# Top-k attention and a mish MLP on one core: where the splits of queries, keys and w_out stand in a slot

**Profiler page.** One profiled execution on the slowest core, in us unless ns is written; L12 is line 12 of the kernel. 1 busy time (PEld: TensorE's weight loads), 2 busy tenths in 40 slices (PEclk: granted clock), 3 DMA queues, 4 the chain that ended last, 5 costly groups with the idle time before them and its releaser, 6 DMA issues.

```text
span 838.8 us, 16813 instructions
## 1 busy us (share of the span) xinstructions
PE 748.3 (89%) x6352; PEld 664.9 (79%) x6352; DVE 701.7 (84%) x1513; ACT 551.3 (66%) x994; POOL 548.8 (65%) x679
## 2 busy tenths in 40 slices
PE   2456878978999999899999999978999999999998
PEld 2346767868888888888888888977888888888896
DVE  5988999967899999898999999958989999997000
ACT  3566685764868685868685868674767676868330
POOL 3678657576667676687676767657576767668233
PEclk9999998989999999999999999989999999999999
DMA  7412000011110000111100000010020000000000
GB/s 243 174 54 107 7 8 12 12 48 36 49 39 18 11 17 11 31 36 48 39 31 11 18 11 18 19 48 7 9 75 9 20 18 10 20 2 14 1 14 25
DMA packets 27857, 28.87 MB, mean 34 GB/s; under 512 B 2432, under 2 KB 20864, under 8 KB 27264
## 3 DMA queue, kind: packets, MB, share of 16 engines
q1 hardware_dynamic: 27776, 27.80, 10.3%
HBM read 23.07 MB, written 4.72 MB: 33 GB/s over the span
## 4 chain that ended last, share of the span: by engine, by line
PE 52%; POOL 25%; ACT 10%; issue 6%; DVE 4%; DMA 2%; ACTq 0%; POOLq 0%
PE ps_u L328 18%; PE ps_y L341 15%; PE ps_s L275 8%; POOL g_lo L550 8%; PE ps_o L312 5%; PE ps_s L289 5%; POOL p_sb L564 5%; POOL g_hi L548 3%; ACT p_sb L410 3%; POOL p_sb L575 2%; POOL w_lo L539 2%; POOL k_lo L528 2%; DVE left L507 2%; DVE top L515 2%; ACT g_raw L444 2%
## 5 line engine op out<-in xcount | busy, mean ns | idle before, releaser
L515 DVE MAX8 top<-left 128x8 f32<-128x576 f32 x432 | 304.1, 746 | 0.0
L328 PE MATMUL ps_u<-xT,win 128*128 128x128 f32 x2304 | 282.0, 282 | 2.1 <-ACT xT L427 2.1
L328 PEld LDWEIGHTS ps_u<-xT,win 128*128 128x128 f32 x2304 | 270.3, 196 | 12.9 <-issue 10.1
L564 POOL TENSOR_TENSOR p_sb<-x_sb,p_sb 128x576 f32<-128x576 f32 x144 | 201.5, 1421 | 68.5 <-ACT p_sb L402 68.5
L507 DVE MATCH_REPLACE8 left<-top,left 128x576 f32<-128x576 f32 x288 | 211.8, 743 | 0.0
L394 ACT ACTIVATE x_sb<-ps_s 128x576 f32<-128x576 f32 x144 | 85.9, 648 | 139.4 <-PE ps_s L275 139.4
L419 ACT ACTIVATE pT<-ps_s 128x640 f32<-128x640 f32 x144 | 92.9, 696 | 63.5 <-PE ps_s L289 63.5
L341 PE MATMUL ps_y<-w_hi,g_hi 128*128 128x512 f32 x288 | 118.5, 412 | 0.7 <-ACT y_sb L450 0.7
L341 PE MATMUL ps_y<-w_hi,g_lo 128*128 128x512 f32 x288 | 112.6, 391 | 0.0
L341 PE MATMUL ps_y<-w_lo,g_hi 128*128 128x512 f32 x288 | 112.3, 390 | 0.0
L402 ACT ACTIVATE p_sb<-x_sb,limit 128x576 f32<-128x576 f32 x144 | 103.6, 773 | 13.0 <-POOL limit L555 13.0
(11 more groups left out here) (38 smaller groups left out, 741.5 us busy)
## 6 DMA issues: line engine op xcount, KB each, us to landing
k_raw<-k_in SPq DMA_DIRECT2D x16, 288.0 KB, 3.3
q_raw<-q_in SPq DMA_DIRECT2D x64, 64.0 KB, 1.8
v_sb<-v_in SPq DMA_DIRECT2D x16, 256.0 KB, 3.1
win<-w_in SPq DMA_DIRECT2D x4, 1024.0 KB, 10.4
g_raw<-w_out SPq DMA_DIRECT2D x8, 512.0 KB, 4.8
y_out<-y_sb SPq DMA_DIRECT2D x16, 256.0 KB, 2.0
q_raw<-q_in SPq DMA_DIRECT2D x8, 128.0 KB, 2.0
v_sb<-v_in SPq DMA_DIRECT2D x16, 32.0 KB, 3.1
```

The source lines that it names most:

```text
L328: mm = pe.matmul(ps_u[:, n % 2, i, :], win[:, k, P * f:P * f + P], xT[:, k, :], start=(k == 0), stop=(k == KC - 1), skip_group_check=True)
L515: dve.max(best[:, t, EIGHT * r + EIGHT:EIGHT * r + 2 * EIGHT], left[:, t, :]).then_inc(found, 1)
L564: pool.tensor_tensor(p, x_sb[:, s % XS, t, :], p, ALU.subtract).then_inc(arg_ready, 1)
```

**Old kernel.**

| | before |
|---|---|
| median of 3 | 839.52 us |
| the profiled execution, its own time | 840.6 us |
| its span | 838.8 us |
| TensorE matmul busy | 748.3 us (89%) |
| VectorE busy | 701.7 us (84%) |
| ScalarE busy | 551.3 us (66%) |
| GpSimd busy | 548.8 us (65%) |
| mean granted TensorE clock | 0.98 |

**Task.**

```python
# q, k, v: (4, 8, 576, 64) fp32; w_in: (512, 2048); w_out: (2048, 512)
scores = (q @ k.transpose(0, 1, 3, 2)) / np.sqrt(64)
kth = np.partition(scores, -32, axis=-1)[..., -32:-31]
scores = np.where(scores >= kth, scores, -1e9)
attn = np.exp(scores - scores.max(-1, keepdims=True))
attn = attn / (attn.sum(-1, keepdims=True) + 1e-9)
x = (attn @ v).transpose(0, 2, 1, 3).reshape(2304, 512)
h = x @ w_in
y = (h * np.tanh(np.where(h > 20, h, np.log1p(np.exp(np.minimum(h, 20)))))) @ w_out
```

**Modification.** On ScalarE the query split of slot s + 3 moves from behind the exponentials to behind the penalties. On GpSimd it moves from slot s + 1, ahead of the exponents, to slot s, behind them; the key splits move to the same slot as ScalarE's, behind the normalisation. The pieces of w_out are split one a slot in slots 0 to 5 and two in slot 6, where it was two a slot in slots 3 to 6. The loads are reordered: the first piece of w_out goes out ahead of the fourth keys, the second ahead of w_in, the others a slot behind the split that frees their buffer. The work itself is the same.

```diff
--- before.py
+++ after.py
@@ -40,7 +40,7 @@
 NEG = -3.0e38
 
 UP_SLOT, MISH_SLOT, DOWN_SLOT = 6, 10, 12
-WCHUNKS, WSLOT = 8, 3
+WCHUNKS = 8
 FPW = FT // WCHUNKS
 
 
@@ -77,6 +77,10 @@
         LAST_USE[_g] = _s
 
 SPLIT_SLOT = {g: g - 3 if g < PPB else LAST_USE[g - PPB] - 2 for g in range(PAIRS)}
+
+
+def w_chunks_at(s):
+    return [c for c in range(WCHUNKS) if min(c, UP_SLOT) == s]
 
 
 def splits_at(s):
@@ -220,31 +224,33 @@
                     t = S * batch_of(m) + T_START[unit_of(m)]
                     sp.dma_start(y_out[t:t + P, :], y_sb[:, :]).then_inc(y_stored, 16)
 
-            for g in range(RAWS):
-                load_k(g)
-                load_q(g)
-            for g in range(PPB):
-                load_v(g)
+            load_k(0)
+            load_q(0)
+            load_k(1)
+            load_q(1)
+            load_v(0)
             load_k(2)
             load_q(2)
+            load_w(0)
             load_k(3)
             load_q(3)
+            for g in range(1, PPB):
+                load_v(g)
+            load_w(1)
             for k in range(KC):
                 sp.dma_start(win[:, k, :], w_in[P * k:P * k + P, :]).then_inc(win_loaded, 16)
-            load_w(0)
-            load_w(1)
             for s in range(DUOS + DOWN_SLOT):
                 if QS + 2 <= s + 4 < DUOS:
                     load_q(s + 4)
+                for c in w_chunks_at(s - 1):
+                    if c + 2 < WCHUNKS:
+                        load_w(c + 2)
+                if s == 1:
+                    load_k(PPB)
+                    load_k(PPB + 1)
                 for g in splits_at(s - 1):
                     if PPB <= g and g + RAWS < PAIRS:
                         load_k(g + RAWS)
-                if s == 0:
-                    load_k(PPB)
-                    load_k(PPB + 1)
-                if 1 <= s - WSLOT < WCHUNKS // 2:
-                    load_w(2 * (s - WSLOT))
-                    load_w(2 * (s - WSLOT) + 1)
                 for g in range(PPB, PAIRS):
                     if LAST_USE[g - PPB] + LAG_PT == s:
                         load_v(g)
@@ -449,13 +455,18 @@
                     act.wait_ge(y_stored, 16 * stores(m - 1))
                 act.activation(y_sb[:, :], ps_y[:, :], ACT.Copy).then_inc(y_copied, 1)
 
-            for s in range(-3, DUOS + LAG_PT):
+            split_k(0)
+            split_q(0)
+            split_k(1)
+            for s in range(-2, DUOS + LAG_PT):
                 if s >= LAG_PT:
                     copy_pT(s - LAG_PT)
                 if 0 <= s - LAG_EXP < DUOS:
                     if s == LAG_EXP:
                         act.wait_ge(p_padded, 1)
                     penalties(s - LAG_EXP)
+                if s + 3 < DUOS:
+                    split_q(s + 3)
                 m, j = divmod(s - UP_SLOT - 1, GROUPS)
                 if m >= 0:
                     copy_up(m, j)
@@ -468,13 +479,11 @@
                     copy_y(m)
                 if 0 <= s - LAG_EXP < DUOS:
                     exps(s - LAG_EXP)
-                for g in splits_at(s):
-                    split_k(g)
-                if s + 3 < DUOS:
-                    split_q(s + 3)
-                if 0 <= s - WSLOT < WCHUNKS // 2:
-                    split_w(2 * (s - WSLOT))
-                    split_w(2 * (s - WSLOT) + 1)
+                if s > -2:
+                    for g in splits_at(s):
+                        split_k(g)
+                for c in w_chunks_at(s):
+                    split_w(c)
                 m, j = divmod(s - MISH_SLOT, GROUPS)
                 if m >= 0 and j == 0:
                     mish(m)
@@ -580,15 +589,10 @@
             pool.affine_select(out=ident[:, :], in_=ident[:, :], compare_op=ALU.not_equal, fill=1.0, base=0,
                                pattern=[[-1, P]], channel_multiplier=1).then_inc(ident_ready, 1)
             pool.memset(p_sb[:, :, :, S:WIDE], 0.0).then_inc(p_padded, 1)
-            def splits(s):
-                for g in splits_at(s):
-                    split_k(g)
-                if s + 3 < DUOS:
-                    split_q(s + 3)
-
-            for s in range(-3, DUOS + LAG_NORM):
-                if s == -2:
-                    splits(-3)
+            split_k(0)
+            split_q(0)
+            split_k(1)
+            for s in range(-2, DUOS + LAG_NORM):
                 if 0 <= s - LAG_NORM:
                     guard(s - LAG_NORM)
                 if 0 <= s - LAG_EXP < DUOS:
@@ -596,15 +600,17 @@
                 m, j = divmod(s - MISH_SLOT - 1, GROUPS)
                 if m >= 0 and j < 2:
                     split_g(m, j)
-                if s > -2:
-                    splits(s - 1)
                 if 0 <= s - LAG_EXP < DUOS:
                     exponents(s - LAG_EXP)
+                if s + 3 < DUOS:
+                    split_q(s + 3)
                 if 0 <= s - LAG_NORM:
                     normalise(s - LAG_NORM)
-                if 0 <= s - WSLOT < WCHUNKS // 2:
-                    split_w(2 * (s - WSLOT))
-                    split_w(2 * (s - WSLOT) + 1)
+                if s > -2:
+                    for g in splits_at(s):
+                        split_k(g)
+                for c in w_chunks_at(s):
+                    split_w(c)
             for m in range(BLOCKS - 2, BLOCKS):
                 for h in range(2):
                     split_g(m, h)
```

**Forecast.** VectorE was taken to lead before about 128 us, TensorE behind it, its scores waiting for q_lo. 839.5 - 32 - 8 + 3.5 - 2 = 801 us, some 3 more for fewer pauses: 798, range 783 to 813.

**Effect.** Faster: a run takes 3.1% less time than it did.

| | before | after |
|---|---|---|
| median (4 runs each) | 839.4 us | 813.39 us (810.82 to 814.87) |
| ratio to before, 95% interval | | 0.9687 (0.9657 to 0.9717) |
| the profiled execution, its own time | 840.6 us | 814.72 us |
| its span | 838.8 us | 812.9 us |
| transposes of slot 12 start at | 135.33 us | 129.25 us |

What follows compares the result with a forecast made beforehand.

Steps and rivals of the forecast that it cites:

- 32 of 42 us back behind the handover: Behind 128 us, mostly around the three batch changes: scores stop waiting for g or keys; 10 of 42 us survive, 32 return.
- 3 more of clock: Early on: fewer TensorE pauses, which cost 4.88 us w_in groups against 3.77 at full clock, may give back some 3 us.
- GpSimd's longest slot, 11.9 us: Mixed blocks: g 3.4, exponents 2.8, q 0.7, normalise 1.5, keys 2.8, small ones 0.7; some 11.9 us, once per block.
- Moving the keys last: GpSimd's slot: keys behind the normalisation, with q_lo split a slot earlier, free the scores; together part of the 32 us.
- my theory of the remainder: Three batch changes: with key subtraction cut, TensorE's pauses before transposes and most half-clock stretches go, giving 797 to 802 us.
- 8 us for w_out: Before about 128 us: two w_out pieces make four slots last 11.8 us; one piece a slot returns VectorE's 8 us.
- The stall at the start: First reciprocal: ScalarE waits for the fifth q load, landing at 30.70 us, so VectorE stalls about 3.5 us.
- 8 - 3.5 + 2 = 6.5 us up to the handover: Before about 128 us: w_out returns 8, the first-reciprocal stall costs 3.5, scores no longer behind g bring handover 2 earlier.

**Why the time fell, and why by less than predicted.**

**The main cause.** The kernel is 26 us faster because the low part of the queries is now made a slot before its scores, instead of behind g and the keys in the slot in which TensorE wants it. With this part of the change alone the kernel took 810.74 us against 839.78 before; the whole change took 813.39. (A slot is counted here from the start of its transposes to the next slot's; the handover, where TensorE takes the lead from VectorE, is near slot 12.) In the traces, TensorE's waits for q_lo and k_lo between 125 and 780 us fall from 28.4 us to none. The prediction had this mechanism, and the direction, right. Its time, 798 us with a range of 783 to 813, lay 15 us below the measured one, and the measured one is 0.4 us above the range. All of these 15 us are behind the handover; ahead of it 6.5 us were forecast and 6.1 came.

The same place in an ordinary block (slot 68), before and after, shows what a slot of this kind gained. Before:

```profile
736.15 2.39 POOL L550 TENSOR_TENSOR g_lo<-g_raw,g_hi 128x1024 fp32r<-128x1024 f32 x1
737.03 1.31 PE L312 MATMUL ps_o<-pT,v_sb 128*64 128x128 f32 x20
738.50 0.45 POOL L534 TENSOR_TENSOR q_lo<-q_raw,q_hi 128x128 fp32r<-128x128 f32 x1
...
739.00 0.53 PE L275 MATMUL ps_s<-k_hi,q_hi 64*128 64x288 f32 x4 [0.66 <-POOL q_lo L534]
```

After:

```profile
710.61 2.39 POOL L559 TENSOR_TENSOR g_lo<-g_raw,g_hi 128x1024 fp32r<-128x1024 f32 x1
711.55 1.31 PE L318 MATMUL ps_o<-pT,v_sb 128*64 128x128 f32 x20
712.80 0.53 PE L281 MATMUL ps_s<-k_hi,q_hi 64*128 64x288 f32 x4
712.96 2.80 POOL L573 TENSOR_TENSOR p_sb<-x_sb,p_sb 128x576 f32<-128x576 f32 x2
```

The scores now start while g_lo still runs, straight behind the products with v.

**The step that failed: 32 of 42 us back behind the handover.** The prediction took 48 us over the least time of 55 slots, put 6 of it down to the mixed blocks, and let 10 of the other 42 survive, so 32, and 3 more of clock, came back. Counted in the same way, from the w_in group of slot 13 to that of slot 68, the 55 slots took 588.6 us before and 568.5 after: 20.2 came back, and 22 survived, not 10. Most of what survived stands at the three changes of batch (slots 14 to 19, 30 to 33 and 50 to 54), where the next batch's keys are split. An estimate from the slots 12 to 73, with 9.83 us as the least of a slot and the mixed blocks' 6 us taken off the changes of batch: away from the changes 11.4 us were to be had and 9.3 came back (3.7 of them in the ordinary slots 34 to 49); at the changes 27.6 were to be had and 10.5 came back (4.5, 0.6 and 5.3). Nothing of the 3 us of clock shows: the mean granted clock was 0.98 in the profile before and 0.974 to 0.985 in the four runs after.

The prediction had added up GpSimd's longest slot, 11.9 us, and called it an overrun that happens once per mixed block. It did not ask in what order that slot's work feeds the next one. Exponentials, guard (the small GpSimd instruction that adds 1e-9 to the sums, ahead of VectorE's reciprocal), g, exponents, normalise and transposes form a chain across two slots, and the keys were moved into its middle: last in a slot is directly ahead of the next slot's guard. At the first change the exponentials end at 171.94 us, GpSimd waits for ScalarE's k_hi and subtracts the keys until 175.51, guards at 175.60, and TensorE stands 2.80 us before its transposes at 184.91; then the clock is low, and the transposes take 2.37 us instead of 1.28. With the keys' subtraction and rounding both cut to 8 of 576 columns, the kernel took 799.61 us: so splitting the keys, as it stands in the kernel after, costs 13.8 of the 15 us by which the forecast missed.

**Moving the keys last was a loss, not a help.** The prediction counted it with the queries, as one move that frees the scores. On the same chip the query splits alone took 810.74 us (810.56 to 811.04) and the query splits with the keys last 814.31 (811.16 to 816.11): 3.6 us dearer. Putting the keys back in the whole change gave 811.22, which alone would not have decided it. In this pair the three changes of batch take 67.7, 43.8 and 57.7 us with the keys last, and 66.8, 41.9 and 56.9 with the keys behind g of the next slot; that is 3.6 us of the 5.3 by which the two profiled executions differ (another 1.6 stand in slot 12, away from the keys). In the old place ScalarE's rounding is long done. In the new one GpSimd waits for it, 15.1 us in seven waits between 125 and 780 us, and the guard stands behind; it waits only 7.1 us less for mish in return (34.4 against 41.5).

The loss itself stands one slot later, in TensorE's clock. With the keys last TensorE pauses 2.74, 2.04 and 2.77 us ahead of slots 17, 33 and 53, and these slots last 12.1, 11.5 and 12.0 us, against 10.5, 9.9 and 10.5 with the keys in the old place: 4.7 us, of which the slots before give 1.1 back. With the keys in the old place the longer pause comes a slot earlier, ahead of slot 16, 32 or 52, and there a low clock costs nothing. Three lines show this: the queries alone, the whole change with the keys put back, and the queries with the keys last.

```profile
174.46 2.37 PE L289 MATMUL ps_s<-ident,p_sb 128*128 128x128 f32 x10 [2.43 <-POOL p_sb L579]
...
175.19 1.28 PE L295 MATMUL ps_s<-ident,p_sb 128*128 128x128 f32 x10 [2.44 <-POOL p_sb L584]
...
187.90 1.32 PE L289 MATMUL ps_s<-ident,p_sb 128*128 128x128 f32 x10 [2.74 <-POOL p_sb L579]
```

Over the 8 us from there the granted clock was 0.79, 1.00 and 0.79. The first two start slot 16, which lasts 12.06 us in both, at either clock, since TensorE then waits for GpSimd anyway; the third starts slot 17, where TensorE does not wait again and 8 us at 0.79 cost 8 x 0.21 = 1.7 us (an estimate; the slot is 1.6 longer).

**What my theory of the remainder missed.** I expected that cutting GpSimd's key subtraction to 8 columns would clear the changes of batch and give 797 to 802 us. It gave 806.13. Cutting ScalarE's rounding of the same keys too gave 799.61: 6.5 us more, where the first cut had given 7.3. Part of the 6.5 is chance: in the profiled executions 4.5 us of it stand at the changes of batch, and 1.6 us in slot 12, where no keys are split: there TensorE paused 2.26 us and the clock fell with the subtraction cut, and with both cut it had fallen a slot earlier, where it cost nothing. At the first change k_hi (1.25 us) stands ahead of a table load (1.28 us) and mish (2.0 us) in ScalarE's slot, and g on GpSimd as well as the copy that TensorE's products with v need come behind them. Both kernels leave out part of the keys' split, so they price it; they are no way to have it. Of the table load, the Trainium skill, ScalarE: Activation LUTs, section "What ACT_TABLE_LOAD costs", says some 1.28 us, as here, and a further drain of about 1.38 us with every switch. That drain does not show here: in the kernel with the subtraction cut the rounding ends at 161.81 us, the table load runs from 161.83 to 163.11, and mish starts at 163.12.

**A second step that was mis-sized: 8 us for w_out.** The prediction read four slots of 11.8 us with two w_out pieces on GpSimd against VectorE's 9.75, and gave the difference back in full for one piece a slot. With the w_out schedule and the loads alone the kernel took 839.16 us, against 839.64: nothing. The reading of the four slots was right: before, VectorE stands 7.9 us in four pauses there, and with the w_out schedule alone 2.0 us in one, since the last slot still has two pieces. But the early pieces stall VectorE by themselves, and that price was missing: in that kernel w_lo runs from 32.76 us, ahead of the first guard, and VectorE stands 4.54 us. TensorE's handover came 2.0 us earlier, and of that the third change of batch took 1.3 back (64.4 against 63.1). There the granted clock behind a pause was 0.62 over 8 us, where before it was 0.79; with one profile for each kernel this may be chance.

**The stall at the start was there, for another reason.** The prediction took 3.5 us for it, since ScalarE would stand at the fifth query load until 30.70 us. In the kernel after, that load lets ScalarE go on at 26.97, the exponentials are done by 29.78, and the guard comes at 33.32, behind w_lo (30.90 to 33.24); VectorE stands 2.26 us. With the queries split early but w_out in its old slots the guard comes at 29.72 and VectorE does not stand at all:

```profile
26.73 0.31 ACT L383 ACTIVATE q_hi<-q_raw 128x128 fp32r<-128x128 f32 x1 [3.87 <-DMA q_raw<-q_in]
...
29.72 0.22 POOL L572 TENSOR_SCALAR denom<-denom 128x2 f32<-128x2 f32 x1 [2.14 <-ACT p_sb L410]
...
30.94 0.15 DVE L497 RECIPROCAL recip<-denom 128x2 f32<-128x2 f32 x1
```

**The start came out right, partly by luck.** Predicted were 8 - 3.5 + 2 = 6.5 us up to the handover; the traces show 6.1 (slot 12 at 129.25 instead of 135.33). Up to the seventh reciprocal (97.68 us before, 94.01 after) it is 3.7: VectorE's four pauses of 7.9 us became 1.9 us in three, and the 2.3 us at the first reciprocal were new. The other 2.4 came at the handover. So in place of the 8, 3.5 and 2 the trace shows 6.0, 2.3 and 2.4, and the errors of the first two partly cancel; the 6.0 is not the w_out schedule's alone either, since with the queries alone these four pauses are down to 5.5 us. The w_out part alone gave 2.0 and the queries alone 5.1 (130.21). The queries help there for the same reason as later: before, q_lo also stood behind two pieces of w_lo and, at the handover, behind g (the scores waited 2.70 us at 128.59).

What stays open: the whole change and the queries with keys last scatter more (810.8 to 816.1 us over nine runs) than the queries alone (810.56 to 811.04 over four). The traces show clock falls after pauses at the changes of batch, and the same slot 17 behind nearly the same pause lasts 13.3 us in the kernel after and 12.1 in the queries with keys last (granted clock over the next 8 us 0.62 and 0.79); but one profile per kernel doesn't prove that this is the scatter.

**What to carry to other kernels.**

Before moving work to the end of an engine's slot, look at what stands first in its next slot and who waits for that: in an in-order stream "last" means "ahead of the next slot's first", and here 2.8 us of keys there cost 3.6 us more than in the busy middle. Split a change of several moves into its parts before crediting any: one part gave 29 us, one nothing, and one took 3.6 back. When a wait is removed, follow the same chain one slot further to find which wait ends last next.

**What the runs showed of the hardware.**

A pause of 2 to 3 us of TensorE can be paid for twice: behind 2.80 us of waiting at 184.91 us the granted clock over 184 to 192 us was 0.57, and a group of transposes took 2.37 us instead of 1.28; after the 2.05 us at 350.08 the clock fell too (slot 32 lasts 12.1 us with the pause, and slot 33 then 11.5, against 9.8 in slot 34). In the kernel with the subtraction cut, a pause of 1.37 us at 184.92 left the transposes at 1.28 us. But the length of the pause alone does not decide it: with the keys put back in the whole change, 2.44 us at 175.19 left the clock full, and 2.42 us at 542.71 lowered it to 0.79 over the next 8 us.

The low clock costs time only in a slot that TensorE leads: slot 16 lasted 12.06 us at a clock of 0.79 with the queries alone and 12.06 at full clock with the keys put back, while slot 17 went from 10.5 to 12.1 us where the pause stood ahead of it.
